# Attention scores with q stored by tile and k by blocks of 64 keys, in a fused attention and mixture-of-experts kernel

### What does this kernel compute?

```python
# q, k, v: (4, 8, 576, 64) float32
scores = scale * np.matmul(q, k.transpose(0, 1, 3, 2))       # scale = 1/8
rel = pos[:, None] - pos[None, :]
slopes = 2.0 ** (-8.0 * (np.arange(H) + 1) / H)
bias = slopes[:, None, None] * (-np.abs(rel))[None, :, :]
mask = (rel >= 0) & (rel < 128)
scores = np.where(mask, scores + bias[None], -1000000000.0)
attn = np.exp(scores - np.max(scores, axis=-1, keepdims=True))
attn = attn / (np.sum(attn, axis=-1, keepdims=True) + 1e-09)
x = np.matmul(attn, v)                  # -> (2304, 512), tokens x features
h = x @ w_in                            # (2304, 2048)
g = np.where(h >= 1, h, np.where(h <= -1, 0.0, (h + 1) ** 2 / 4))
x = g @ w_out
# then: tokens with x @ w_skip > 0 go through one of 8 experts (argmax of x @ w_gate)
```

### What does the change do?

q lies in memory tile by tile, and k by blocks of 64 keys with the four pairs of heads inside a block; both are loaded one tile at a time, tile t + 2 with the values of tile t, instead of three tiles at a time. The first half of tile 0 comes ahead of the first bias table, and the bias tables of the two late kinds come later. The scores of odd heads are written in natural key order by one matmul of 192 columns, as even heads' are; the odd heads' bias is not rotated any more, and the products with the values take `v_sb` and `shifted_v` the other way round for odd heads. With this a shifted tile is used one tile longer, so the load into its place waits for one tile more. GpSimd makes the late bias tables two heads at a time after groups 2 to 7, instead of six heads after groups 1 and 3. Two loads of weights move from tiles 4 and 9 to 5 and 10, one from 10 to 12. The copy of the attention output and its splits are rearranged to match the layout.

```diff
-        even = np.where(seen, -4.0 * (q - k), MASKED)
-        base[:, kind, 0], base[:, kind, 1] = even, np.roll(even, HQ, axis=1) / 2.0
+        base[:, kind, 0] = np.where(seen, -4.0 * (q - k), MASKED)
+        base[:, kind, 1] = base[:, kind, 0] / 2.0
...
-        xt_all, A_XT, _ = at("xt_all", [P, NCH, KD, CT], F32)
+        xt_all, A_XT, _ = at("xt_all", [P, NT, KD, P], F32)
...
-        q_sb = at("q_sb", [P, NCH, KD, CT], F32, A_XT)[0]
+        q_sb = at("q_sb", [P, NT, KD, P], F32, A_XT)[0]
-        k_sb, _, place = at("k_sb", [P, KD, N], F32, A_KEEP)
+        k_sb, _, place = at("k_sb", [P, N // HQ, KD, HQ], F32, A_KEEP)
...
-        PIECES = ((0, 0, 2), (0, 2, 4), (1, 0, 4), (2, 0, 4), (3, 0, 4), (6, 0, 4), (9, 0, 4), (12, 0, 4), (15, 0, 4))
-        PIECE_END = (1, 1, 2, 3, 6, 9, 12, 15, NT)
...
-        BIAS_AFTER = {1: SEAM, 3: SEAM + 1}
+        BIAS_AFTER = {2: (SEAM, 2, 4), 3: (SEAM, 4, 6), 4: (SEAM, 6, 8), 5: (SEAM + 1, 2, 4), 6: (SEAM + 1, 4, 6), 7: (SEAM + 1, 6, 8)}
...
-        LOADED_AFTER = {4: (0, "in"), 8: (0, "out"), 9: (1, "in"), 10: (1, "out")}
+        LOADED_AFTER = {5: (0, "in"), 8: (0, "out"), 10: (1, "in"), 12: (1, "out")}
...
-            def load_q(i):
-
-                t, lo, hi = PIECES[i]
-                if PIECE_END[i] - t < TPC:
-                    piece = (slice(None), t // TPC, slice(lo, hi), slice(P * (t % TPC), P * (t % TPC) + P))
-                else:
-                    piece = (slice(None), slice(t // TPC, PIECE_END[i] // TPC))
-                sp.dma_start(q_sb[piece], q_d[piece]).then_inc(s[f"q_in{i}"], 16)
-
-            def load_k(i):
-
-                t, lo, hi = PIECES[i]
-                sp.dma_start(k_sb[:, lo:hi, P * t:P * PIECE_END[i]], k_d[:, lo:hi, P * t:P * PIECE_END[i]]).then_inc(s[f"k_in{i}"], 16)
+            def load_scored(t, lo, hi, sem):
+
+                sp.dma_start(q_sb[:, t, lo:hi, :], q_d[:, t, lo:hi, :]).then_inc(s[sem], 16)
+                b = slice(BLOCKS * t, BLOCKS * t + BLOCKS)
+                sp.dma_start(k_sb[:, b, lo:hi, :], k_d[:, b, lo:hi, :]).then_inc(s[sem], 16)
+
+            def load_tile(t):
+
+                load_scored(t, 0, KD, f"qk_in{t % QK}")
 
             def load_values(t):
 
...
 
             def load_shifted(u):
 
-                after(sp, s["pv_done"], QUADS * 2 * (u - VR + 1))
+                if u >= VR:
+                    sp.wait_ge(s["pv_done"], QUADS * 2 * (u - VR + 2))
                 sp.dma_start(shifted_v[:, u % VR, :], v_d[P * u:P * u + P, :]).then_inc(s[f"u_in{u % VR}"], 16)
 
             def load_weights(i, which):
...
                 sp.wait_ge(s["gated"], r + 1)
                 sp.dma_start(xr_d[bass.ds(CT * r, CT), :].rearrange("(t p) d -> p t d", p=P), x_rows[:, :, :]).then_inc(s["x_stored"], 16)
 
+            load_scored(0, 0, PAIRS, "qk_first")
             sp.dma_start(bias_edge[:, 0, 0:2, :], base_d[:, 0, :, :]).then_inc(s["base_first"], 16)
-            load_q(0)
-            load_k(0)
-            load_q(1)
-            load_k(1)
-            sp.dma_start(bias_late[:, :, 0:2, :], base_d[:, 2:4, :, :]).then_inc(s["base_rest"], 16)
-            sp.dma_start(bias_edge[:, 1, 0:2, :], base_d[:, 1, :, :]).then_inc(s["base_rest"], 16)
+            load_scored(0, PAIRS, KD, "qk_in0")
+            load_tile(1)
+            sp.dma_start(bias_late[:, 0, 0:2, :], base_d[:, 2, :, :]).then_inc(s["base_rest"], 16)
             sp.dma_start(cst[:, :], cst_d).then_inc(s["cst_in"], 16)
-            load_q(2)
-            load_k(2)
+            load_tile(2)
             load_values(0)
             load_shifted(0)
             load_shifted(1)
-            load_q(3)
-            load_k(3)
+            load_tile(3)
             load_values(1)
             load_shifted(2)
-            load_q(4)
-            load_k(4)
+            sp.dma_start(bias_late[:, 1, 0:2, :], base_d[:, 3, :, :]).then_inc(s["base_seam"], 16)
+            sp.dma_start(bias_edge[:, 1, 0:2, :], base_d[:, 1, :, :]).then_inc(s["base_seam"], 16)
+            load_tile(4)
             load_values(2)
             load_shifted(3)
             load_values(3)
-            load_q(5)
-            load_k(5)
+            load_tile(5)
             sp.dma_start(wgs[:, :, :], w_gs.rearrange("(t p) e -> p t e", p=P)).then_inc(s["rest_in"], 16)
             sp.dma_start(tok[:, :], tok_d).then_inc(s["rest_in"], 16)
 
             sp.sem_inc(s["x_stored"], 32)
-            load_q(6)
-            load_k(6)
             for t in range(4, NT):
                 load_shifted(t)
                 load_values(t)
-                if t in (5, 7):
-                    load_q(7 if t == 5 else 8)
-                    load_k(7 if t == 5 else 8)
+                if t + 2 < NT:
+                    load_tile(t + 2)
                 if t in LOADED_AFTER:
                     load_weights(*LOADED_AFTER[t])
             load_shifted(NT)
...
-            def slopes(t):
-
-                for h in range(2, H):
+            def slopes(t, lo, hi):
+
+                for h in range(lo, hi):
                     nc.gpsimd.tensor_scalar(bias(t, h), bias(t, h % 2), 2.0 ** (h % 2 - h), 1.0, ALU.mult, ALU.mult).then_inc(s["bias_done"], 1)
 
             def scale(g):
...
                     nc.gpsimd.tensor_scalar(p, p, rden[:, g % PZ, h:h + 1], 1.0, ALU.mult, ALU.mult).then_inc(s["scaled"], 1)
 
             pool.wait_ge(s["base_first"], 16)
-            slopes(0)
-            pool.wait_ge(s["base_rest"], 32)
-            slopes(1)
+            slopes(0, 2, H)
+            pool.wait_ge(s["base_rest"], 16)
+            slopes(1, 2, H)
             def w_lower(b):
 
                 raw, hi, lo = (w[:, b % 4, :] for w in weights(*SPLITS[b // 4]))
...
             for g in range(NG):
                 scale(g)
                 if g in BIAS_AFTER:
-                    slopes(BIAS_AFTER[g])
+                    if g == min(BIAS_AFTER):
+                        pool.wait_ge(s["base_seam"], 32)
+                    slopes(*BIAS_AFTER[g])
                 if g in EARLY:
                     w_lower(EARLY[g])
 
...
                if g == 2 and h == 0:
-                    dve.wait_ge(s["base_rest"], 32)
+                    dve.wait_ge(s["base_rest"], 16)
+                if g == 2 * SEAM and h == 0:
+                    dve.wait_ge(s["base_seam"], 32)
                 if t in BIAS_AT and hh > 1:
                     dve.wait_ge(s["bias_done"], BIAS_AT[t] + hh - 1)
                 stand_alone(dve, s["dve_passed"])
...
-                nc.vector.tensor_copy(xt_all[:, t // TPC, PAIRS * half:PAIRS * half + PAIRS, P * (t % TPC):P * (t % TPC) + P],
+                nc.vector.tensor_copy(xt_all[:, t, PAIRS * half:PAIRS * half + PAIRS, :],
                                       both[:, :].rearrange("p (m n) -> p m n", m=2)[:, :, 0:P]).then_inc(s["xt_copied"], 1)
 
             def attention(i):
...
-                i = piece_of(t, half)
-                if g < 2 or half == 0:
-                    pe.wait_ge(s[f"q_in{i}"], 16)
-                    pe.wait_ge(s[f"k_in{i}"], 16)
+                if g == 0:
+                    pe.wait_ge(s["qk_first"], 32)
+                elif g == 1 or half == 0:
+                    pe.wait_ge(s[f"qk_in{t % QK}"], 32 * (t // QK + 1))
 
                 after(pe, s["shifted"], HG * (g - 1))
                 for m in range(PAIRS):
                     for qh in range(2):
                         for r in range(2):
-                            row, q0, k0 = slice(D * r, D * r + D), P * (t % TPC) + HQ * qh, P * (t - 1) + HQ * qh
-                            dst, pair = SCORES[g % 2][r][HQ * qh:HQ * qh + HQ, KW * m:KW * m + KW], PAIRS * half + m
-                            parts = ((0, HQ), (HQ, HQ), (P, HQ)) if t == 0 else ((0, P), (P, HQ)) if r else ((0, KW),)
-                            for o, n in parts:
-                                at_ = (o + HQ * r) % KW
-                                end = pe.matmul(dst[:, at_:at_ + n], q_sb[row, t // TPC, pair, q0:q0 + HQ], k_sb[row, pair, max(k0 + o, 0):max(k0 + o, 0) + n],
+                            row, pair, b0 = slice(D * r, D * r + D), PAIRS * half + m, BLOCKS * (t - 1) + qh
+                            dst = SCORES[g % 2][r][HQ * qh:HQ * qh + HQ, KW * m:KW * m + KW].rearrange("p (b n) -> p b n", n=HQ)
+                            for b, n in ((0, 1), (1, 1), (2, 1)) if t == 0 else ((0, KW // HQ),):
+                                first = max(b0 + b, 0)
+                                end = pe.matmul(dst[:, b:b + n, :], q_sb[row, t, pair, HQ * qh:HQ * qh + HQ], k_sb[row, first:first + n, pair, :],
                                                 start=True, stop=True)
                             if m == PAIRS - 1:
                                 end.then_inc(s["scores_done"], 1)
...
                     return x[:, D * (HG * half + h):D * (HG * half + h) + D]
 
                 for qh in range(2):
-                    v_all = shifted_v[:, t % VR, :] if qh else v_sb[:, max(t - 1, 0) % VR, :]
```

(39 more changed lines are left out.)

### What does the profiler show before the change?

One profiled execution on the slowest core, in us unless ns is written; L12 is line 12 of the kernel. 1 busy time (PEld: TensorE's weight loads), 2 busy tenths in 40 slices (PEclk: granted clock), 3 DMA queues, 4 the chain that ended last, 5 costly groups with the idle time before them and its releaser, 6 DMA issues.

```text
span 529.9 us, 12128 instructions
## 1 busy us (share of the span) xinstructions
PE 504.9 (95%) x4345; PEld 452.5 (85%) x4345; DVE 355.0 (67%) x1043; ACT 221.8 (42%) x584; POOL 216.4 (41%) x294
## 2 busy tenths in 40 slices
PE   4899999989999999999999999999999999999994
PEld 4787888778999899988999989999899998999983
DVE  3777788936652368864588745887358874588842
ACT  4878889927532322223322333223232222422221
POOL 4956678733322223333433324333243332533332
PEclk9999999997999999999999999999999999999998
DMA  8898743209100030001100021000210002100021
GB/s 242 302 385 286 272 173 123 82 5 382 53 2 0 1 119 1 2 28 33 60 0 0 0 59 60 0 0 0 59 60 0 0 0 59 60 2 0 1 59 62
DMA packets 22877, 40.18 MB, mean 76 GB/s; under 512 B 2464, under 2 KB 8736, under 8 KB 22832
## 3 DMA queue, kind: packets, MB, share of 16 engines
q1 hardware_dynamic: 22320, 39.51, 22.2%
q0 software_dynamic: 512, 0.08, 0.1%
HBM read 30.85 MB, written 8.74 MB: 75 GB/s over the span
## 4 chain that ended last, share of the span: by engine, by line
PE 90%; issue 2%; ACT 2%; POOL 2%; DVE 2%; DMA 1%; SPq 1%; DVEq 0%; ACTq 0%
PE bank L1015 13%; PE bank L1017 13%; PE bank L1016 13%; PE bank L1131 13%; PE bank L1132 13%; PE bank L1130 13%; PE bank L1037 4%; PE both L1078 3%; PE bank L1047 3%; PE both L1085 2%; ACT probs L552 1%; POOL probs L438 1%; PE bank L1053 1%; DMA bias_edge<-in_base 1%; DVE probs L706 0%
## 5 line engine op out<-in xcount | busy, mean ns | idle before, releaser
L462 POOL TENSOR_TENSOR g_l<-g_tmp,g_h 128x384 fp32r<-128x384 f32 x96 | 120.3, 1254 | 271.1 <-ACT g_h L609 256.9
L602 ACT ACTIVATE g_tmp<-g_tmp 128x384 f32<-128x384 f32 x96 | 50.3, 524 | 210.3 <-DVE g_tmp L851 210.3
L1015 PE MATMUL bank<-xt_h,win_h 128*128 128x384 f32 x384 | 130.6, 340 | 2.4 <-DVE g_tmp L856 2.4
L1017 PE MATMUL bank<-xt_h,win_l 128*128 128x384 f32 x384 | 130.2, 339 | 0.0
L1016 PE MATMUL bank<-xt_l,win_h 128*128 128x384 f32 x384 | 129.7, 338 | 0.0
L1132 PE MATMUL bank<-wout_h,g_l 128*128 128x512 f32 x288 | 113.9, 395 | 0.0
L1131 PE MATMUL bank<-wout_l,g_h 128*128 128x512 f32 x288 | 113.9, 395 | 0.0
L1130 PE MATMUL bank<-wout_h,g_h 128*128 128x512 f32 x288 | 113.0, 392 | 0.0
L851 DVE TENSOR_SCALAR g_tmp<-bank 128x384 f32<-128x384 f32 x96 | 53.0, 552 | 68.6 <-PE bank L1017 67.8
L761 DVE CUSTOM_DVE_ANT_0 both<-x_rows_sb,gates 128x512 f32<-128x512 f32 x90 | 96.6, 1115 | 0.0
L856 DVE TENSOR_TENSOR g_tmp<-bank,g_tmp 128x384 f32<-128x384 f32 x96 | 53.5, 558 | 53.4 <-ACT g_tmp L602 53.4
(11 more groups left out here) (80 smaller groups left out, 511.5 us busy)
## 6 DMA issues: line engine op xcount, KB each, us to landing
shifted_v<-in_v SPq DMA_DIRECT2D x19, 256.0 KB, 6.1
v_sb<-in_v SPq DMA_DIRECT2D x18, 256.0 KB, 3.1
out<-x_rows_sb SPq DMA_DIRECT2D x6, 768.0 KB, 3.7
win_raw<-in_w_in SPq DMA_DIRECT2D x4, 1024.0 KB, 7.6
wout_raw<-in_w_out SPq DMA_DIRECT2D x4, 1024.0 KB, 7.3
x_rows<-x_rows_sb SPq DMA_DIRECT2D x5, 769.5 KB, 5.6
q_sb<-in_q SPq DMA_DIRECT2D x5, 768.0 KB, 7.7
k_sb<-in_k SPq DMA_DIRECT2D x5, 768.0 KB, 9.4
```

The source lines that it names most:

```text
L462: nc.gpsimd.tensor_tensor(g_l[:, f % 4, :], g_tmp[:, f % 2, :], g_h[:, f % 4, :].bitcast(F32), ALU.subtract).then_inc(s["g_lo"], 1)
L1015: pe.matmul(dst, ah, bh, start=(i == 0), stop=False)
L1017: last = pe.matmul(dst, al, bh, start=False, stop=end)
```

### What were the times without the change?

| what | value |
|---|---|
| median of 3 runs | 531.06 us (529.49 to 531.76) |
| the profiled execution | 531.49 us, span 529.9 us |
| TensorE matmul busy | 504.9 us (95%) |
| VectorE busy | 355.0 us (67%) |
| ScalarE busy | 221.8 us (42%) |
| GpSimd busy | 216.4 us (41%) |
| granted TensorE clock, mean | 0.989 |

### Did it help?

Run time went down by 1.6%.

The changed kernel takes 522.43 us (median of 4 runs, 520.53 to 523.52) where the kernel before takes 531.12 us: ratio 0.9837, 95% interval 0.9811 to 0.9863, 8.7 us less. On a second chip it took 524.47 us against 530.55 us, ratio 0.9892 (0.9863 to 0.9921), 5.7 us less by the ratio. Executions more than 1.5% above the fastest of their kernel are left out of the ratios. The profiled execution after took 523.52 us with a span of 521.9 us.

A forecast was written before the change was run, and what follows sets the result against it. Attention, roughly the first 112 us, was taken as bound by TensorE with ScalarE almost level. Matmul 2.5, late data 2.5 and start 1 sum to 6 us, 531.06 to 525.0 us, range 519.5 to 529.5.

The forecast's parts named there:

- The single matmul: Odd heads' scores in attention: one 192-wide product instead of 128 and 64, about 0.2 us a group, 2.5 us in twelve groups.
- Nothing for the matmul once weights are split: Attention from group 13 on: ScalarE's work with splits of weights takes about 2.5 us a group, so no gain was counted.
- Late data: Six TensorE waits before scores, 4.3 us in sum, read as data late behind large loads; even loads should free 2.5 us.
- The start: TensorE idle 2.3 us between 10 and 15 us; scattered slopes on GpSimd and smaller first loads give back about 1 us.
- The opposing case: Shifted values, loaded a tile later, miss their 6.6 us: 0.5 us in each of 16 tiles, 8 us, 533 us; slower 0.06.

### Why was the prediction right, and what it mis-sized?

The forecast was 525.0 us with a range of 519.5 to 529.5 and 0.80 for faster. Measured: 522.43 us against 531.12, and 524.47 against 530.55 on another chip; both within the range. The sum of 6 us came near to the 5.7 of the second chip in part by luck: one term was too large, one too small, and the size of the third was read from rows of mostly another kind.

**The main cause.** The kernel became faster because values, q and k and the scaling on GpSimd no longer come late in the first 45 us. With q and k loaded by three tiles again and the late bias tables made in lumps again, but the single matmul kept, the kernel took 528.65 us and its ratio to the kernel before was 0.9960, against 0.9892 for the changed kernel: 3.6 us of 5.7, with an uncertainty of about 2 us. At the end of tile 4 the changed kernel is 5.9 to 6.7 us ahead of the kernel before; with the two parts put back it is only 0.6 us ahead. (That profile also has 3.4 us at half clock from 13.4 us on. Its tile 0 ended 0.4 us later than in the profile with the tables in lumps alone, which has no such stretch, so the clock is a small part of this.) With the two matmuls put back as well the ratio was 1.0001 (0.9969 to 1.0032). Each of the three parts put back alone gave a time whose interval overlaps the changed kernel's, so the single sizes below rest on the traces more than on the times.

**The single matmul: right in kind, too large in size.** The forecast took 0.2 us off each of twelve groups, 2.5 us in all, as the difference between 0.83 us in which weight loads were busy and 0.64 us of streaming. These are not two states of one thing: as many columns stream before as after. With the two matmuls put back alone the kernel took 525.53 us, 1.1 us more. With the other two parts put back as well, they made a difference of 2.2 us; each of these has an uncertainty of about 2 us. The kernels with two matmuls also have more instructions of TensorE, and their profiles have more of the waits for instructions that are told below (2.9, 2.2 and 9.4 us in three profiles, against 0 to 3.1 in five with one matmul). Whether that is a part of the gain is open: one profile of a kernel says little about its other executions, and the one with 9.4 us was the longest of twelve.

**Nothing for the matmul once weights are split: right in size.** The forecast took ScalarE's work as a floor of about 2.5 us a group from group 13 on. In the second profile of the changed kernel one group in three takes 2.63 us from group 12 on and the undisturbed others 2.46 or 2.47, 2.52 us on average; with two matmuls every undisturbed group takes 2.54 us. The long groups do not look like TensorE's own work: in the first profile the groups 12 and 21, which would have been long, took 2.47 and 2.46 us where TensorE had lost time in a wait (0.40 and 1.04 us) two groups before. Which engine sets them is not shown. ScalarE does its share of a split two groups ahead of the long one, GpSimd one group ahead.

**Late data: the gain was there, and the waits read as its sign were mostly of another kind.** The forecast read six waits of TensorE before scores (4.3 us in all) as data that came late behind large loads, and expected 2.5 us back. Late data did cost time: with the loads by three tiles put back alone, the shifted values of tile 3 landed 8.7 us after their issue, TensorE waited 2.50 us for them, tiles 3 and 4 took 3.9 us longer, and the kernel took 526.51 us, 2.0 us more. In the kernel before the same product waited 1.14 us. But four of the kernel before's waits, 2.9 us, stood in the middle of one group's score products, where the program waits for no semaphore at all. They did not go away: the changed kernel has three of 0.6 to 1.5 us, in one profile, and none in the other. In the chain of waits of the changed kernel one of them splits the four transposes of a group:

```profile
52.26 0.65 PE bank L1029 x16
52.91 0.48 PE bank L1039 x3
53.39 1.45 issue
```

and the DMA view of the changed kernel from 52.5 to 53.7 us has, among 226 packets of data:

```profile
DMA packets 228, 0.44 MB, mean 369 GB/s; under 512 B 22, under 2 KB 22, under 8 KB 226
...
q8 instruction: 1, 0.02, 5.1%
```

This packet of instructions, 16 KB, landed at 53.58 us, and TensorE went on at 54.84. In six profiles (before, changed, and four experiments) there are 14 such waits over 0.35 us between 16 and 90 us, and every one ends 1.26 to 1.62 us after a 16 KB packet on this queue has landed. The profile of the kernel with all three parts put back has six more, of 0.45 to 2.97 us, that end 1.27 to 1.55 us after one. Their place says more. With TensorE's records numbered in order of time, weight loads and its sequencer's included, each of the 20 waits ends at number 193 or 194 of a block of 256. So TensorE waited each time at the same place in a block of 256 instructions, whatever the instruction did. I take them for instructions that come late. About 100 such places are passed in eight profiles between 16 and 90 us, and 20 had the wait: the DMA engines were at least 61% busy in the stretch from 4 to 1 us before its end, but as busy before many crossings that had none. No run changed the supply of instructions by itself.

The Trainium skill, Runtime: NRT & Kernel Launch, section Instruction fetch mechanics, says that each engine's instructions are refilled in blocks of 16 KiB (256 instructions) over a queue of their own and that crossing a block is mostly hidden. The size, the count of 256 and the queue agree with the trace; at 20 of about 100 crossings the cost was not hidden, 0.4 to 3.0 us each time.

**The start: underestimated.** Spreading the tables and smaller first loads were given 1 us together. The changed kernel was 2.6 us ahead of the kernel before at the end of tile 0. Six tables in a row hold GpSimd for 2.4 us while the scaling of the next group is ready. With the tables in lumps put back alone, and their loads ahead of those for tiles 2 and 3 again, tile 2 ended 1.5 to 2.3 us later, and the kernel took 525.85 us, 1.4 us more.

**The opposing case came once, and small.** It was that shifted values, asked for a tile later, would miss the 6.6 us that they have, in most tiles. In the changed kernel they landed 3.8 us after their issue in the median. One load, issued at 34.45 us behind 1 MB of weights, took 6.5 us and landed at 40.9; the timeline of TensorE shows the product that followed:

```profile
41.10 0.34 PE L1070 MATMUL both<-probsT,v_sb 128*64 128x64 f32 x4 [0.40 <-issue]
```

That is 0.40 us in one tile, against the 0.5 us in each of sixteen tiles that the case needed. Another load took 7.6 us and cost nothing, as TensorE had just lost 1.04 us in a wait of the kind told above. The danger itself was real: with q and k loaded by three tiles and the shifted values still asked for a tile late, the wait was 2.50 us with the tables spread and 2.14 us with them in lumps. Small even loads are what kept it away.

**The clock, which the forecast left out.** At the start of the dense layer the granted clock was half, 1.2 GHz, for 6.8 us in the profile before, and 2.4 GHz all through in the first profile after, behind the same few microseconds in which TensorE had little to do while attention ran out. That looks like 2.7 us won, and it is not part of the change: the second profile of the same changed kernel had the half-speed stretch of 6.8 us and needed 412.7 us after attention instead of 409.8, nearly as the kernel before (412.5). The Trainium skill, TensorE: Matmul & The Clock Gate, section What's actually happening, says that activity releases the gate and that low activity brings the half clock back; the trace agrees for the profile before, with TensorE busy 1.14 of 4.00 us between 116 and 120 us and half clock from about 119 us on. In the first profile after it was busy 1.16 of 4.00 us in the same stretch of the work (110.7 to 114.7 us), and the clock stayed full.

The two profiles of the changed kernel have almost the same span, 521.9 and 521.5 us, by opposite ways: attention ended 3.2 us later in the first, with the waits in the middle of groups, and the dense layer ran 2.9 us faster.

### What carries over to other kernels?

Before a gap of TensorE is put down to late data, look where it stands: a gap within a run of products that share one wait is not a wait for data. Count the instructions up to each gap: a fixed step between them, here a multiple of 256, points at the supply of instructions. Size a saving in small matmuls that run side by side by their share of the chain of waits, not by the sum or the span of their records, and then look which other engine sets the period. Large early loads for later tiles cost most through the small load that is queued behind them, so the order in the queue should follow the order of need.

### What did the runs show of the hardware?

Waits of TensorE in the middle of a group of matmuls, 0.37 to 2.97 us long, came 20 times in seven of eight profiles between 16 and 90 us. Each ended 1.26 to 1.62 us after a 16 KB packet on the instruction queue had landed, and each at record 193 or 194 of a block of 256 records of TensorE; about 80 other crossings of that place had no such wait. Executions of one kernel differ by this: attention ended at 112.0 us in one profile, with three such waits of 3.1 us together, and at 108.8 us in another of the same kernel, with none.

At half clock 38 dense products fitted into a stretch of 10 us that held 52 at full clock, where the mean granted clock was 0.71. Whether the stretch appears, and whether it lasts 3.4 or 6.8 us, differed between executions: the time after attention was 409.8 us without it (two profiles), 411.2 to 411.4 us with 3.4 us of it (three), and 412.5 to 412.7 us with 6.8 us of it (three).

Splitting four of the eight score products of a group, each of 192 columns, into 128 and 64 columns cost 0.08 us with four quadrants at work, a tenth of the time of the scores, though it raised the number of records by half.
